# Sums of squares, weight ranges and gate products rearranged in the first stage of an attention and two-MoE kernel

**Trace summary.** The page is one execution under the profiler, slowest core; times in us unless marked ns, Lnnn a source line. Parts: engine busy times, 40 slices in busy tenths (PEclk is TensorE's granted clock), DMA queues, the critical chain, the costliest instruction groups (busy, mean ns, idle before and its releaser), DMA issues.

```text
span 1482.2 us, 29239 instructions
## 1 busy us (share of the span) xinstructions
PE 1265.5 (85%) x10275; PEld 1017.0 (69%) x10275; DVE 974.9 (66%) x2672; ACT 521.6 (35%) x1146; POOL 386.0 (26%) x418
## 2 busy tenths in 40 slices
PE   7795897439899999999999724879999999999997
PEld 6683795338687888888888613556667585767676
DVE  5689536867666667766655577867787868773222
ACT  4545214413344444444443301313233323323443
POOL 5414324631111111111111102122232231423331
PEclk9997658869999999999999955979999999998999
DMA  8694735242445544654511002112031212132110
GB/s 291 226 389 174 297 119 207 102 132 88 156 158 185 184 160 161 198 194 150 178 34 48 24 6 87 72 30 95 27 107 34 96 44 86 51 98 87 42 48 25
DMA packets 59705, 181.19 MB, mean 122 GB/s; under 512 B 8656, under 2 KB 22864, under 8 KB 56496
## 3 DMA queue, kind: packets, MB, share of 16 engines
q1 hardware_dynamic: 41328, 136.72, 26.7%
q0 software_dynamic: 11472, 31.24, 6.5%
q10 hardware_dynamic: 6768, 11.36, 2.1%
HBM read 128.38 MB, written 50.91 MB: 121 GB/s over the span
## 4 chain that ended last, share of the span: by engine, by line
PE 48%; DVE 17%; issue 8%; ACT 3%; POOL 2%; DMA 1%; ACTq 0%; POOLq 0%; SPq 0%; DVEq 0%
PE bank L942 12%; PE bank L860 11%; PE bank L881 10%; PE bank L924 8%; PE bank L956 3%; DVE W L1768 2%; DVE arena L1566 2%; DVE arena L1743 2%; PE bank L966 1%; DVE arena L1524 1%; DVE arena L1245 1%; PE bank L847 1%; PE bank L909 1%; ACT arena L1132 1%; POOL arena L1952 1%
## 5 line engine op out<-in xcount | busy, mean ns | idle before, releaser
L860 PE MATMUL bank<-arena,W 128*128 128x256 f16 (+1 forms) x2256 | 248.8, 270 | 29.3 <-DVE arena L1492 29.3
L860 PEld LDWEIGHTS bank<-arena,W 128*128 x2256 | 211.0, 100 | 63.7 <-issue 34.4
L881 PE MATMUL bank<-W,arena 128*128 x2064 | 239.7, 276 | 0.0
L942 PE MATMUL bank<-W 128*128 128x256 f16 (+1 forms) x1920 | 236.1, 281 | 2.5 <-DVE W L1768 2.5
L924 PE MATMUL bank<-W 128*128 128x512 f16 (+1 forms) x1152 | 223.6, 347 | 1.7 <-DVE W L1768 1.2
L881 PEld LDWEIGHTS bank<-W,arena 128*128 128x128 f16 x2064 | 201.3, 98 | 29.9
L942 PEld LDWEIGHTS bank<-W 128*128 128x128 f16 (+1 forms) x1920 | 189.3, 104 | 26.0 <-DVE W L1768 2.7
L1768 DVE SCALAR_TENSOR_TENSOR W<-bank,W 128x512 f16<-128x512 f32 (+1 forms) x192 | 110.7, 592 | 115.4 <-ACT W L1168 115.0
L1524 DVE SCALAR_TENSOR_TENSOR arena<-bank,arena 128x512 f16<-128x512 f32 (+1 forms) x188 | 116.2, 640 | 101.6 <-ACT arena L1103 101.5
L1976 POOL DMA_INDIRECT out<-arena,W x80 | 84.1, 1051 | 324.5 <-ACT arena L1177 309.8
L924 PEld LDWEIGHTS bank<-W 128*128 128x128 f16 x1152 | 108.5, 99 | 81.8 <-issue 6.6
(11 more groups left out here) (280 smaller groups left out, 1611.4 us busy)
## 6 DMA issues: line engine op xcount, KB each, us to landing
arena<-w SPq DMA_DIRECT2D x64, 512.0 KB, 4.4
w_halves<-arena SPq DMA_DIRECT2D x32, 512.0 KB, 5.2
W<-w_halves SPq DMA_DIRECT2D x8, 2048.0 KB, 9.0
W<-w SPq DMA_DIRECT2D x6, 2048.0 KB, 11.9
arena<-rows_by_expert SPq DMA_DIRECT2D x39, 258.0 KB, 4.1
rows_mixed<-arena ACTq DMA_DIRECT2D x39, 258.0 KB, 4.1
arena<-vT SPq DMA_DIRECT2D x9, 1024.0 KB, 6.3
W<-q SPq DMA_DIRECT2D x14, 640.0 KB, 4.4
```

The lines of the kernel that those rows point to most:

```text
L860: m = e.matmul(bank[c // 2][:, (c % 2) * 2 * P:(c % 2) * 2 * P + n], expert_w(i, wl * KC * FF + k_ * FF + c * P, P), x16[:, (xl * KC + k_) ...
L881: m = e.matmul(y_bank(i, t)[:, 0:CE], h[:, a:a + P], expert_w(i, W2H + (2 * c + wl) * CE, CE), start=(c == 0 and wl == 0 and hl == 0), sto ...
L942: m = e.matmul(yb[0:rows, 0:C], h2[:, a:a + rows], wb[:, 2 * HW + (2 * c + wl) * C:2 * HW + (2 * c + wl + 1) * C], start=(c == 0 and hl == ...
```

**Starting point.**

| | us |
|---|---|
| median of 3 runs (1,477.08 to 1,481.27) | 1,479.89 |
| the profiled execution | 1,483.88 |
| its span | 1,482.2 |
| TensorE busy (matmul) | 1,265.5 (85%) |
| VectorE busy | 974.9 (66%) |
| ScalarE busy | 521.6 (35%) |
| GpSimd busy | 386.0 (26%) |
| x products of the row tiles, first and last start | 77.0 and 287.0 |
| first product of the first MoE, start | 318.54 |

**Reference program.**

```python
qn = q / (norm(q, axis=1) + 1e-6);  kn = k / (norm(k, axis=1) + 1e-6)   # [2, 5056, 256], norms over the 5056 rows
a  = softmax(kn.T @ qn / tau)                                           # 256 x 256 for each batch
x  = (v @ a).reshape(10112, 256)
# first MoE, 8 experts, 256 -> 1024 -> 256: each row goes to argmax(x @ w_gate)
x  = gate * sigmoid(x @ w_output_gate)[e] * (relu(x @ w1[e]) @ w2[e])
# second MoE, same sizes: at most 10112 // 8 rows for each expert, in order of logits = x @ w_gate
out = relu(x @ w1[e]) @ w2[e]
```

**Modification.** The squares' sums are kept for five rows of columns at once (640-row chunks are added as 128 x 1,280 elements), so that one wide add replaces a strided reduction and a narrow add; the first chunk of each batch is squared straight into the sums; the softmax's column sums take five matmuls in place of one. The weights' ranges come from a sum of scaled squares on ScalarE instead of a maximum on VectorE, in the first stage and for the second MoE's weights in the second. The weights of experts 0 to 3 are loaded behind the last q and k chunk. The eight gates run one by one between row tiles, from two buffers instead of four; x has three PSUM banks instead of four; groups are placed two tiles later; no weight pieces run during the second softmax, and one or two per tile run after it. In the second stage the pieces of maxima and halves alternate, and `rows_low(0)` goes ahead of `rows_scaled(1)`.

```diff
-    due = {1: 0, 2: 1, 8: 2, 14: 3, 24: 4, 33: 5, 43: 6, 57: 7}
+    due = {16: 0, 18: 1, 20: 2, 22: 3, 24: 4, 35: 5, 39: 6, 53: 7}
+    gates = {36 + 2 * n: n for n in range(EX)}
...
-        if j % G == 1 and j > G or j == NT:
-            order.append(("place", (j - 2) // G, 0))
-        if j in (33, 37):
-            order.extend(("gload", (j - 33) + n, 0) for n in range(4))
+        if j % G == 3 and j > G or j == NT:
+            order.append(("place", (j - 4) // G, 0))
+        if j == 33:
+            order.extend(("gload", n, 0) for n in range(2))
+        if j in gates:
+            order.append(("gate", gates[j], 0))
+            if gates[j] + 2 < EX:
+                order.append(("gload", gates[j] + 2, 0))
...
-        if j in (37, 43):
-            order.extend(("gate", (0 if j == 37 else 4) + n, 0) for n in range(4))
...
-        if j >= 4:
+        for _ in range(0 if j < 4 or quiet else 1 if j < 33 else 1 + j % 2):
             order.extend(prep.step())
...
     for e_ in range(EX):
-        steps += (tops[e_ + 1] if e_ + 1 < EX else []) + lows[e_]
+        for n in range(4):
+            steps += (tops[e_ + 1][n:n + 1] if e_ + 1 < EX else []) + lows[e_][n:n + 1]
...
-    norm_acc = r.take(BATCH * 2 * C)
-    norm_part = r.take(2 * C)
+    norm_acc = [r.take(J * C) for _ in range(2)]
...
-    x_bank = (bank[0], bank[1], bank[6], bank[7])
+    x_bank = (bank[0], bank[1], bank[6])
...
+    def squared(e, moe, e_, n, raw, out):
+
+        done = 4 * (moe * EX + e_) + n
+        if moe == 0 and n == 0:
+            e.wait_ge(t_w[e_], 16)
+        if done:
+            e.wait_ge(s_top, done)
+        e.activation(out, raw, ACT.Square, scale=2.0 ** W_SQ,
+                     accum_out=weight_cols(moe, e_)[0][:, n:n + 1]).then_inc(s_top, 1)
...
+                if n % PER_B == 0:
+                    if b:
+                        e.wait_ge(s_colsum, b)
+                    for acc, x in zip(norm_acc, chunk_views(n)):
+                        e.activation(acc, x, ACT.Square).then_inc(s_square, 1)
+                    continue
...
+            elif kind == "top":
+                squared(e, 0, n, s, raw1[n][:, s % 2 * (HW // 2) + s // 2 * HW:][:, 0:HW // 2], squares)
...
-                m = e.tensor_reduce(out=tops[:, n:n + 1], in_=raw1[e_][:, i * HW + a:i * HW + b], axis=AX.X, op=ALU.max,
-                                    apply_absolute_value=True)
...
-                    if nj > 1:
-                        e.wait_ge(s_dve, own.n)
-                        e.tensor_reduce(out=norm_part[:, i * C:(i + 1) * C],
-                                        in_=sq_buf[i][:, 0:nj * C].rearrange("p (j c) -> p c j", j=nj), axis=AX.X,
-                                        op=ALU.add).then_inc(s_free, 1)
...
+                    e.tensor_tensor(out=acc, in0=acc, in1=sq_buf[i][0:rows, 0:nj * C], op=ALU.add).then_inc(
+                        s_ksum_v if i else s_qsum, 1)
...
-                m = nj
-                while m > 1:
-                    h = m // 2
-                    e.tensor_tensor(out=sq_buf[1][:, 0:h * C], in0=sq_buf[1][:, 0:h * C],
-                                    in1=sq_buf[1][:, (m - h) * C:m * C], op=ALU.add).then_inc(s_pool, own.up())
...
+                    e.tensor_tensor(out=acc, in0=acc, in1=sq_buf[1][0:rows, 0:nj * C], op=ALU.add).then_inc(s_ksum_p, 1)
```

More of the change, by code:

```diff
@@ L39 @@
 PHASES = EX - 1
-W_TOP, X_TOP = 3, 2
+G_TOP, X_TOP = 3, 2
+W_SQ, W_UP, W_DOWN = 20, 213, 41
 Y_UP, Y_DOWN = 196, 58
@@ L132, in chunk, with tile @@
             order.append(("load", n + RING, 0))
-    def tile(j):
+    def tile(j, quiet=False):
         if j < NT:
@@ L140, in tile @@
                 order.append(("v", j // G + 2, 0))
-        if j % G == 1 and j > G or j == NT:
-            order.append(("place", (j - 2) // G, 0))
-        if j in (33, 37):
-            order.extend(("gload", (j - 33) + n, 0) for n in range(4))
-        if j == 47:
+        if j % G == 3 and j > G or j == NT:
[6 more added lines that the diff above has]
+                order.append(("gload", gates[j] + 2, 0))
+        if j == 53:
             order.append(("gtop", 0, 0))
-        if j == 51:
+        if j == 56:
             order.append(("gscale", 0, 0))
-        if j in (37, 43):
-            order.extend(("gate", (0 if j == 37 else 4) + n, 0) for n in range(4))
         if j in due:
@@ L176, in first_stage @@
         order.append(("soft", 1, s))
-        tile(j)
+        tile(j, quiet=True)
         j += 1
@@ L412, in program @@
     qk_buf = [r.take(2 * J * C) for _ in range(RING)]
-    sq_buf = [r.take(J * C) for _ in range(2)]
-    norm_acc = r.take(BATCH * 2 * C)
-    norm_part = r.take(2 * C)
+    norm_acc = [r.take(J * C) for _ in range(2)]
     rq = r.take(C)
@@ L425, in program @@
                                                r.take(G), r.take(G * EX))
+    squares = r.take(HW // 2, BF16)
+    sq_buf = [arena[:, VT0 - WE + i * J * C:VT0 - WE + (i + 1) * J * C] for i in range(2)]
     v_buf = [arena[:, VT0 + i * KC * G * P:VT0 + (i + 1) * KC * G * P] for i in range(2)]
@@ L430, in program @@
     slot1 = sb("slot1", [P, XG * G], U32)
-    g_buf = [W[:, p_ * WS + i * KC * FF:p_ * WS + (i + 1) * KC * FF] for p_ in (7, 5) for i in range(2)]
+    g_buf = [W[:, p_ * WS + i * KC * FF:p_ * WS + (i + 1) * KC * FF] for p_ in (PLACE5,) for i in range(2)]
     g_scaled = aT
@@ L557, in program @@
         sem("s_fold_ps"), sem("s_fold"))
-    s_top, s_allmax, s_scale, s_high, s_low = sems("s_top", 2), sems("s_allmax", 2), sems("s_scale", 2), sems(
+    s_top, s_allmax, s_scale, s_high, s_low = sem("s_top"), sems("s_allmax", 2), sems("s_scale", 2), sems(
         "s_high", 2), sems("s_low", 2)
-    s_prep = sem("s_prep")
-    t_g = sems("t_g", 4)
+    t_g = sems("t_g", 2)
     s_gate_ps, s_gtop, s_gmax, s_gscaled, s_gsplit = (
@@ L631, in x_parts @@
         return [(0, P, 0)] if t0 + P <= N else [(0, P, 1)] if t0 >= N else [(0, N - t0, 0), (N - t0, P, 1)]
-    x_bank = (bank[0], bank[1], bank[6], bank[7])
+    x_bank = (bank[0], bank[1], bank[6])
+    sums = lambda n: n + 1 - (n // PER_B + 1)
+    KP, PB = sums(POOL_SUMS - 1), PER_B - 1
     def group_view(t, n):
@@ L642, in program @@
     low_n = lambda s_: sum(kind == "low" for kind, _, _ in prep[:s_])
+    top_n = lambda s_: sum(kind == "top" for kind, _, _ in prep[:s_])
     order2 = second_stage()
@@ L674, in sync_program @@
             elif kind == "gload":
-                if n < 4:
+                if n < 2:
                     e.wait_ge(s_fold, BATCH * KC)
                 else:
-                    e.wait_ge(s_gate_ps, n - 3)
-                e.dma_start(g_buf[n % 4], w2t[n]).then_inc(t_g[n % 4], 16)
+                    e.wait_ge(s_gate_ps, n - 1)
+                e.dma_start(g_buf[n % 2], w2t[n]).then_inc(t_g[n % 2], 16)
             elif kind == "w":
@@ L684, in sync_program @@
                     e.wait_ge(s_fold, BATCH * KC)
-                if n == EX - 2:
-                    e.wait_ge(s_gate_ps, EX)
+                elif n == PLACE5 - 1:
+                    e.wait_ge(s_qsum, 2 * PB)
+                    e.wait_ge(s_ksum_v, 2 * PB - KP)
                 e.dma_start(raw1[n], w1[n]).then_inc(t_w[n], 16)
@@ L711, in raw_load @@
             if s_ >= RAW:
-                e.wait_ge(s_prep, s_ - RAW + 1)
+                if prep[s_ - RAW][0] == "low":
+                    e.wait_ge(s_low[1], low_n(s_ - RAW) + 1)
+                else:
+                    e.wait_ge(s_top, 4 * EX + top_n(s_ - RAW) + 1)
             e.dma_start(raw2[s_ % RAW], w2[e_][:, i * HW + a:i * HW + b]).then_inc(t_raw2[s_ % RAW], 16)
@@ L720, in split_store @@
             rows = w2_dram[e_ * P:(e_ + 1) * P, :]
-            e.wait_ge(s_prep, s_ + 1)
+            e.wait_ge(s_low[1], j + 1)
             if i == 0:
@@ L760, in tensor_program @@
                 nq, nk = bank[2 * b][:, C:2 * C], bank[2 * b + 1]
-                acc_q = norm_acc[:, (2 * b) * C:(2 * b + 1) * C]
-                acc_k = norm_acc[:, (2 * b + 1) * C:(2 * b + 2) * C]
-                e.wait_ge(s_qsum, PER_B * (b + 1))
+                acc_q, acc_k = norm_acc
                 if b == 0:
-                    e.wait_ge(s_ksum_p, PER_B)
+                    e.wait_ge(s_ksum_p, PB)
                 else:
-                    e.wait_ge(s_ksum_v, len(CHUNKS) - POOL_SUMS)
-                e.matmul(nq, ones_f[:, :], acc_q, start=True, stop=True)
+                    e.wait_ge(s_ksum_v, 2 * PB - KP)
                 for h in range(KC):
-                    m = e.matmul(nk[:, C + h:C + h + 1], acc_k[:, h * P:(h + 1) * P], ones_f[:, 0:1],
-                                 start=True, stop=True)
+                    for j in range(J):
+                        e.matmul(nk[:, C + h:C + h + 1], acc_k[:, j * C + h * P:j * C + (h + 1) * P], ones_f[:, 0:1],
+                                 start=(j == 0), stop=(j == J - 1))
+                e.wait_ge(s_qsum, PB * (b + 1))
+                for j in range(J):
```

(96 more changed lines are left out.)

12 lines of the change are left out of this document (3 added, 9 removed).

**Estimate beforehand.** First stage limited by VectorE until 150 us, then TensorE; later tiles by ScalarE and TensorE about equally; next stage by TensorE. Gains of 16, 4, 18 and 2 us sum to 40, giving 1,440 us, between 1,415 and 1,470.

**After the run.** Slower: a run takes 3.9% more time than it did.

The kernel became slower: 1,536.05 us (median of 4 runs, 1,533.88 to 1,540.27) against 1,478.5 us for the kernel before (now the median of 4 runs), a ratio of 1.039 (95% interval 1.036 to 1.0421). The profiled execution took 1,537.54 us, its span is 1,535.8 us.

| us | before | after | difference |
|---|---|---|---|
| last product of q and k, start | 123.2 | 119.4 | -3.8 |
| first row tile's product, start | 77.0 | 83.6 | +6.6 |
| gates, first to last start | 166.3 to 225.0 | 162.5 to 233.5 | |
| last row tile's product, start | 287.0 | 301.1 | +14.1 |
| first product of the first MoE, start | 318.5 | 333.8 | +15.3 |

A forecast was written before the change was run, and what follows sets the result against it.

The forecast's parts named there:

- 40 us were forecast to be gained: Whole kernel: 16 and 4 us around the chunks, 18 us in later row tiles, 2 us in the next stage; faster 0.86.
- 2 us were forecast to be gained: Second stage: taken as bound by TensorE, it may give 2 us.
- 16 us were to come back there: 100 to 150 us: sums give back 15 us, maxima about 12 on VectorE; TensorE's 30 us becomes the limit; 16 us counted.
- 4 us earlier: Before 100 us: 4 us, since four weight loads no longer share the DMA engines with q and k.
- an estimate of 1.6: Each chunk's sum on VectorE: one wide add of 1.6 us replaces a 2.389 us strided reduction and a 0.43 us add.
- 46 row tiles at 2.2 us, in place of 2.65: After the chunks: ScalarE's copies, squares and weight pieces make some 2.2 us a tile, TensorE about the same; 18 us gained.
- The way named for a slower end: Squares ahead of copies hold PSUM banks: 46 tiles 0.4 us longer, 32 squares delay next stage's relus; about 1,492 us; slower 0.09.
- VectorE's savings: Chunk sums become one wide add each; 32 maxima, 39 us, leave VectorE in the first stage, as many in the next.

**Why the prediction was wrong.**

40 us were forecast to be gained, and 57 us were lost.

**The main cause is a wait in the second stage, where 2 us were forecast to be gained.** There the second MoE's weights are prepared beside the first MoE, each expert's in four quarters. The change also moved VectorE's step that turns an expert's range into a scale: from one item of rows behind the fourth quarter to right at it. VectorE then waits for GpSimd's reduction over the partitions, 44.1 us in eight waits, and holds up the low halves that TensorE's next products need. The stage went from 527.1 to 571.3 us, which is 44.2 of the 53.6 us by which the span grew. With nothing but this step put at the end of the item, the stage took 529.5 us and the kernel 1,501.2 us instead of 1,536.0. The forecast took this stage as bound by TensorE. It counted the busy time that VectorE loses (35.7 us measured in this stage) and, as a risk, ScalarE's squares, but not the place of the one step that waits for GpSimd.

**VectorE's sums and maxima were said to hold the stretch from 100 to 150 us: 16 us were to come back there, and 4 us earlier.** This was mis-sized: the last product of q and k and the first gate each started 3.8 us earlier. The wide add took 1.708 us against an estimate of 1.6, and VectorE's busy time in that stretch fell from 47.25 to 22.10 us, so its work went as forecast. But the chunks ended at about 123 us, so half of the stretch lay behind them, and between 80 and 120 us TensorE had been busy 32.3 of 40 us already: at most 7.7 us were to be had there. A wait of 7.7 us for VectorE went there, and one of 6.0 us came: right behind the chunks TensorE now waits for the row tiles' copies, because ScalarE's first square stands ahead of them and waits 7.25 us for the weights, whose load was put behind the last chunk. The first row tile's product came at 83.6 instead of 77.0 us: the first softmax's column sums took 6.4 us instead of 1.8, and ScalarE squares the next batch's first chunk, 2.4 us, ahead of the softmax. The weight loads were worth more than the 4 us at the end of the chunks and nothing in the end: with the first four experts' weights loaded and prepared early again, in a kernel without the 44.1 us of waits above and without a wait for v (below), the chunks ended 9.5 us later and the whole took the same time (1,493.9 against 1,492.7 us).

**46 row tiles at 2.2 us, in place of 2.65, were to give 18 us.** This lost 20 us instead. No row gives the 2.65: from the 33rd to the 78th tile the kernel before took 125.6 us, 2.8 us a tile, and the changed one 145.4 us, 3.2 us a tile. The forecast worked the 2.2 us out for ScalarE and took TensorE's share as about the same, without a clock for it. But TensorE alone was busy 105.7 us of those 125.6, 2.35 us a tile, at a granted clock of 0.74, and 113.1 us, 2.5 us a tile, at 0.67 in the changed kernel; through the gates it was busy without a gap at 0.57 in both. The rest of the loss is idle time, and 15.0 us of that is one wait for v, whose load stood behind that of expert 7's weights in SyncE's program, and those waited for the splits. With only the weights' load put behind v this wait was gone, and the first MoE began 6.1 us earlier; 7.0 us went into waits for ScalarE's copies.

**The way named for a slower end**, 1,492 us, had the direction and about a fifth of the size (12 of 57 us). It said that squares ahead of the copies make 46 tiles 0.4 us longer each and that 32 squares are felt by the next stage's relus. The 0.4 us a tile was measured, but by luck in part: 15.0 of those 20 us are the wait for v, which it did not name. With both waits moved away (the scales at the end of the item, expert 7's weights behind v) and the first stage's ranges back on VectorE the time did not move (1,492.7 us either way), so taking the squares off ScalarE gives nothing by itself. The relus were not delayed in a measurable way: with all squares left on ScalarE in the second stage it took 2.4 us more than before.

**What was right:** VectorE's savings. The gates spread between row tiles, over which the forecast averaged, are a gain too: with both waits moved away and the gates put back into two blocks (and expert 6's load behind them) the kernel took 13.8 us more.

**What stays open:** about 11 us over the kernel before are left when both waits are moved away. In that trace the 45 row tiles take 11.4 us more than before, most of it TensorE's products at a lower clock; why is not shown. That x has three PSUM banks in place of four was not tested by itself.

**What to carry to other kernels.**

When a change moves work off an engine, look in every stage that it touches for the steps that wait on a third engine, and see whether they keep their distance from what they wait for: an in-order engine that is only two thirds busy still stops everything behind such a wait. The same goes for a DMA queue: a load with a late condition belongs behind the loads that are needed first. And price each engine's work in a stage from rows of that stage, TensorE's at the clock that was granted there.

**What the runs showed of the hardware that was not expected.**

GpSimd's reduction over the partitions takes 0.39 us, but each of the eight in the second stage is preceded by idle time in which it waits for nothing that the trace shows, 54.3 us in all or 6.8 us each, with two pool-configuration instructions in its queue. The cast behind it runs without such instructions; the subtraction after that cast (L1962) has two again and comes after 65.6 us in eight waits, 8.2 us each. The kernel before has the same (54.1 us in seven and 58.8 us in eight waits), hidden behind an item of distance. The Trainium skill, "GPSIMD Engine Reference", section 2.1 "Instruction dispatch", says that the first call of a freshly loaded routine pays about 6 us for loading its code. The trace agrees with the size, and shows such a time at each of the eight calls, not only at the first; that the operations in between make the code load again would explain it, but no run tests it.

TensorE was not always granted the full clock while it was busy without a gap. Windows of the gates, first in the kernel before:

```profile
166.00:225.00 59.00, 58.70 (x286) 55.65 (x286) 17.84 (x36) 12.33 (x28) 17.64 (x17) 0.57 0.54 210
```

and three stretches in the kernel after:

```profile
160.00:195.00 35.00, 32.49 (x128) 28.92 (x129) 8.42 (x22) 12.76 (x29) 8.04 (x9) 0.51 0.81 310
195.00:212.00 17.00, 17.00 (x107) 15.20 (x108) 5.59 (x7) 8.57 (x20) 8.13 (x7) 0.80 0.50 170
212.00:235.00 23.00, 23.00 (x89) 20.90 (x89) 8.40 (x22) 7.36 (x16) 1.34 (x2) 0.50 0.32 106
```

From 212 to 235 us it stayed at the half level, 1.2 GHz, although it was busy all the time; between 195 and 212 us, as busy, it was granted the full level, 2.4 GHz, for part of the time. The three gates that began between 194 and 209 us took 3.8 to 4.0 us each, the other five 6.8 to 7.0 us.
